# The first layer of two mixtures of experts, its products cut into halves of 64 weight columns

### What is the reference?

```python
N, D, E, F = (2304, 512, 8, 1024)          # tokens, width, experts, hidden width
scores = np.where(mask, scale * q @ k.T, -1e9)
x = softmax(scores) @ v                    # 4 batches, 8 heads, 576 tokens, 64 wide
# a mixture: each token goes to its best expert e, up to a capacity
h = np.maximum(x_e @ w1[e], 0.0)           # 512 -> 1024, the first layer
y = h @ w2[e]                              # 1024 -> 512, the second layer
out[token] = gate[token] * y
# the second mixture takes the tokens with x @ w_skip > 0, and adds x to its output
```

### Which lines change?

Each product of 128 columns of weights becomes two of 64 columns. They write the lower and the upper 64 partitions of the same PSUM region and stream the same `xT`, all 128 columns of it (`n` keeps its default). The row steps stay outside the halves: lower half, upper half, next row step.

```diff
-                def hidden(js, slot):
+                def hidden(js, slot, n=P):
+
                     for j in js:
                         for c in range(DC):
-                            last = mm(hTp[j // 4][:, j % 4, :], w1s[slot][:, c, j * P:(j + 1) * P], xT[:, c, :],
-                                      start=(c == 0), stop=(c == DC - 1))
+                            for a in (0, P // 2):
+                                last = mm(hTp[j // 4][a:a + P // 2, j % 4, 0:n], w1s[slot][:, c, j * P + a:j * P + a + P // 2],
+                                          xT[:, c, 0:n], start=(c == 0), stop=(c == DC - 1))
                         if j % 4 == 3:
                             last.then_inc(p.h_ready, 1)
```

### What does the profiler show before the change?

The page is one execution under the profiler, slowest core; times in us unless marked ns, Lnnn a source line. Parts: engine busy times, 40 slices in busy tenths (PEclk is TensorE's granted clock), DMA queues, the critical chain, the costliest instruction groups (busy, mean ns, idle before and its releaser), DMA issues.

```text
span 661.8 us, 16469 instructions
## 1 busy us (share of the span) xinstructions
PE 642.2 (97%) x5360; PEld 561.3 (85%) x5361; DVE 370.6 (56%) x1033; ACT 268.5 (41%) x657; POOL 214.9 (32%) x336
## 2 busy tenths in 40 slices
PE   7999999999999999999999999999999999999997
PEld 6788777777778888999888889987889998999996
DVE  4887998997887533377444366335611561411144
ACT  4676666666652122255221144224121542321142
POOL 6654457457340322232222223221212321121112
PEclk7999999999999999999999999999999999999999
DMA  7845747536321658113511078850482789411101
GB/s 245 216 160 169 263 152 225 185 122 198 113 75 52 173 182 311 33 39 105 222 32 32 32 285 323 348 222 35 149 326 66 301 327 370 160 48 48 32 18 35
DMA packets 30621, 106.38 MB, mean 161 GB/s; under 512 B 7214, under 2 KB 7726, under 8 KB 28017
## 3 DMA queue, kind: packets, MB, share of 16 engines
q1 hardware_dynamic: 20512, 81.55, 34.8%
q0 software_dynamic: 8912, 22.36, 10.2%
q10 hardware_dynamic: 1152, 1.87, 0.9%
HBM read 83.96 MB, written 28.63 MB: 170 GB/s over the span
## 4 chain that ended last, share of the span: by engine, by line
PE 82%; DVE 7%; DMA 4%; issue 3%; POOL 2%; ACT 1%; ACTq 0%; POOLq 0%; DVEq 0%
PE ps L1567 32%; PE ps L1575 25%; PE ps L1472 6%; PE ps L1416 5%; PE ps L1447 4%; PE ps L1479 3%; DVE negmax L827 2%; DMA rows<-queue 2%; PE ps L1539 2%; PE ps L1407 2%; PE ps L1545 1%; PE ps L1440 1%; PE ps L1553 1%; DMA queue<-pad 1%; ACT probs L1242 1%
## 5 line engine op out<-in xcount | busy, mean ns | idle before, releaser
L1567 PE MATMUL ps<-xT,w 128*128 128x128 f32 x1344 | 159.5, 276 | 1.2 <-issue 1.0
L1567 PEld LDWEIGHTS ps<-xT,w 128*128 128x128 f32 x1344 | 155.2, 192 | 5.0 <-issue 3.0
L1575 PE MATMUL ps<-w_hi,hT_hi 128*128 128x512 f32 x256 | 104.6, 409 | 1.2 <-DVE hT_lo L1096 1.2
L1575 PE MATMUL ps<-w_lo,hT_hi 128*128 128x512 f32 x256 | 100.3, 392 | 0.0
L1575 PE MATMUL ps<-w_hi,hT_lo 128*128 128x512 f32 x256 | 99.9, 390 | 0.0
L1242 ACT ACTIVATE probs<-ps,negmax 128x128 f32<-128x128 f32 (+3 forms) x128 | 66.1, 525 | 50.6 <-DVE negmax L827 50.5
L1567 PE MATMUL ps<-xT,w_last 128*128 128x128 f32 x704 | 86.3, 277 | 0.0
L1567 PEld LDWEIGHTS ps<-xT,w_last 128*128 128x128 f32 x704 | 82.3, 192 | 3.0 <-issue 2.2
L1308 ACT ACTIVATE hT_hi<-ps 128x512 fp32r<-128x512 f32 x64 | 38.0, 593 | 115.1 <-PE ps L1567 115.1
L1096 DVE SCALAR_TENSOR_TENSOR hT_lo<-ps,hT_hi 128x512 fp32r<-128x512 f32 x64 | 44.2, 691 | 63.2 <-ACT hT_hi L1308 60.3
L544 POOL DMA_INDIRECT out<-xs,idxo x32 | 37.4, 1168 | 110.7 <-DVE xs L1129 103.2
(11 more groups left out here) (190 smaller groups left out, 964.7 us busy)
## 6 DMA issues: line engine op xcount, KB each, us to landing
w2all<-in_moe_w SPq DMA_DIRECT2D x10, 2048.0 KB, 13.3
w<-in_moe_w SPq DMA_DIRECT2D x7, 2048.0 KB, 8.3
rows<-queue POOLq DMA_DIRECT2D x36, 257.0 KB, 3.0
w2all<-in_moe_w SPq DMA_DIRECT2D x16, 512.0 KB, 6.9
w<-in_moe_w SPq DMA_DIRECT2D x12, 512.0 KB, 4.7
w_last<-in_moe_w SPq DMA_DIRECT2D x3, 2048.0 KB, 9.2
vn<-in_v SPq DMA_DIRECT2D x16, 320.0 KB, 3.1
out<-pad SPq DMA_DIRECT2D x4, 1152.0 KB, 7.8
```

What stands on the lines that cost most here:

```text
L1567: last = mm(hTp[j // 4][:, j % 4, :], w1s[slot][:, c, j * P:(j + 1) * P], xT[:, c, :], start=(c == 0), stop=(c == DC - 1))
L1575: last = mm(yp, h_[:, j, :].bitcast(f32r), w_[:, j, :].bitcast(f32r), start=(j + n == 0), stop=(j == FC - 1 and n == 2))
```

### How fast was the old version?

| what | value |
|---|---|
| this execution's time / its span | 663.4 us / 661.8 us |
| TensorE busy (PE), matmul records | 642.2 us (97%), 5360 |
| weight loads (PEld) | 561.3 us (85%), 5361 |
| VectorE / ScalarE / GpSimd busy | 370.6 / 268.5 / 214.9 us |
| granted TensorE clock, mean | 0.994 |
| chain that ended last | PE 82%; L1567 (first layer) 32%, L1575 (second layer) 25% |
| L1567, matmul records | 1344 + 704 = 2048, busy 159.5 + 86.3 us |
| L1567, mean of one matmul / of one weight load | 276 to 277 ns / 192 ns |
| L1553 (chunk logits), matmul records | 136, eight for each of 17 tiles |

### What was predicted before the run?

The prediction took TensorE, busy 97% of the span, as the bound. It summed 663.8 + 13 (first-mixture boundaries) + 3.7 (second) - 5.5 (cheaper pairs) = 675 us, 670 with the larger gain, and forecast 674 us, range 664.5 to 683.

### Faster or slower?

New time over old: 1.0196, so slower.

The changed kernel takes 676.21 us (675.46 to 678.17), against 663.76 us before (662.78 to 664.08): ratio 1.0196, 95% interval 1.0179 to 1.0212. It is 12.5 us slower. The forecast was 674 us, range 664.5 to 683.

What follows compares the result with a forecast made beforehand.

Steps and rivals of the forecast that it cites:

- the array runs empty at each change of width: TensorE, between full and narrow groups: next group starts only 70 ns before the last one's modelled end, not some 250.
- 95 ns for entering a group of 64-column products and 149 ns for leaving it: First layer's narrow groups on TensorE: the extra cost of each entry and each exit over today.
- Little gain in the products: First layer's 2048 full-width records: pairs at 109 ns make each 2.7 ns cheaper, 5.5 us in all.
- the work per full-width record is set by its 128 streamed columns: First layer on TensorE: streamed columns set a full-width record's work, 111.7 ns each in the second mixture.
- 13 us forecast for the boundaries: First mixture: transposes, chunk logits and added logits cut the layer in four; about 0.78 us a tile, times 17.
- the 5.5 us of gain: First layer, both mixtures: 2048 records each cheaper by 2.7 ns as pairs of halves; 10 us at 53.3 ns.
- next to no idle time to hide this in: TensorE, busy 97% of the span, cannot hide the costs of entering and leaving narrow groups.
- 3.7 us forecast for the boundaries: Second mixture: one narrow group a tile costs 0.245 us at entry and exit, times 15.
- a stall of the instruction supply: TensorE at the loops' jumps back, with twice as many instructions for this layer: time up to 683 us or so.
- The rival, 656 us by cheaper pairs without drains,: Drains don't occur for 64-column groups or hide the shorter weight load: 656 us; chance of faster 0.13.

Runs made afterwards that it cites:

- its repeat: The changed kernel run once more without further edits, as partner of the run with 128 semaphore increments: 676.81 us against 663.24 for the kernel before, ratio 1.021.

### Why was the prediction right?

The direction and the size held: 676.2 us against 674 forecast, a loss of 12.5 us against 10.2. The mechanism that carried it, the cost of changing the width of the weights between 128 and 64 columns, is shown; in detail several terms of the sum were mis-sized or missing and offset each other, so the closeness of the total is partly luck.

- **Main cause, as forecast: the array runs empty at each change of width.** The forecast took 95 ns for entering a group of 64-column products and 149 ns for leaving it. Measured, in starts of records: entry 230 to 318 ns behind the second layer and 109 to 203 ns behind transposes (88 and 94 more); on leaving, the next product starts 203 ns after the last narrow one, where the next pair would have followed after 102 ns. That is some 100 more and not 149: the forecast took narrow products to start evenly 54.5 ns apart, but they start as pairs, 6 to 7 ns apart and then 102 to 103. Another 50 ns a group are paid behind the entry, where the second pair starts 153 ns after the first. Together they give the forecast's sum a group, by luck. The weight loads show why: the first load of the new width starts 200 ns after the last product of the old one did, instead of alongside it. Two runs separate this from the number of records. With every other 128-column block of the second mixture in halves, half of that mixture's narrow records but four groups a tile, the kernel took 678.9 us against 662.5; with that whole mixture in halves, one group a tile, it took 668.5. With the added logits of the changed kernel in halves too, which takes two changes a tile away and adds instructions, it took 668.4 us instead of 676.2.

- **Little gain in the products, as forecast, but for another reason.** A pair of halves takes 109 ns and a full record 111.7, as read from the attention's narrow products. The step "the work per full-width record is set by its 128 streamed columns" was wrong: with 64 columns streamed, a full-width record still takes 111 ns (and 112 with nine), a pair of halves 61. The full record is bounded by its weight load, the pair by the streaming, and with 128 streamed columns the two happen to be nearly equal. The halves do run side by side: with the row steps of one half put ahead of the other's, the records that start a tile alone are 109 ns apart, though half as wide.

- **First mixture: 13 us forecast for the boundaries, less half of the 5.5 us of gain, so about 10; 8 measured.** With halves there alone the kernel took 670.7 us against 662.5, and the first mixture lengthened by 8.0 us. A steady tile went from 14.46 to 15.07 us, 0.61, where the forecast has 0.78 - 0.17 = 0.61. Times 16 such tiles this would be 9.8 us; "next to no idle time to hide this in" was the weak step, since five waits of the kernel before became shorter or went (0.1 to 0.6 us each from start to start, some 1.6 us together). That the steady tile came out to 0.01 us is luck too: the late second records of full groups behind narrow ones (133 ns in place of 31 in the added logits, some 50 ns in each group of transposes, together 0.2 us a tile) were not in the sum, and against them the group behind the 32-column logits had its second record late before the change already (214 ns, now 153), so its boundaries cost less than forecast.

- **Second mixture: 3.7 us forecast for the boundaries, less 2.6, so about 1; some 5 to 6 measured.** With halves there alone the kernel took 668.5 us against 662.5. Its boundaries are as small as forecast: with only the first four blocks of a tile in halves it took 665.3 against 663.9, and where waits and clock are taken out of the trace with that mixture alone in halves, some 1.3 us are left. What was missing in the sum is a stop of TensorE before one tile, 1.3 to 2.3 us in four traces; a row load that came up to 1 us late in some, with a longer wait of some 0.5 us behind it; and in two traces a stretch at the lower clock behind such idle time (a mean of 0.59 and 0.64 over 4 us), which cost 1.6 to 1.7 us (the changed kernel's first-layer products behind its stop took 8.87 us, in its repeat 7.21). The prediction had a stall of the instruction supply as a way to 683 us, not in the sum. With 128 more instructions ahead in TensorE's program the stop shrank from 2.3 to 0.84 us, which supports that reading; it is not proved, since in two traces the stop's end doesn't match the end of an instruction fetch.

- **The rival, 656 us by cheaper pairs without drains,** failed on its condition that the changes of width cost nothing: between groups of 64 and of 128 columns the next product starts 203 ns after the last, as between 32 and 128 columns before (202 to 205).

### What carries over to other kernels?

Before cutting a product into column halves, compare one full record's pitch (start to start) with a pair's at the number of columns that you stream: here 112 and 109 ns at 128 columns, so next to nothing to gain, but 111 and 61 at 64, where the weight load and not the streaming was the bound. Count the changes of weight width, not the products: each narrow group between full ones costs 0.2 to 0.3 us here, so keep one width in a stretch and give small products in between the width of their neighbours. Judge such a change from start to start across group boundaries, since the group's busy time fell while the kernel slowed.

### What did the runs show that was not expected?

- A full-width fp32 record with 9 streamed columns follows the last after 112 ns, as one with 128 does.
- A pair of 64-column fp32 records with 64 streamed columns takes 61 ns, little over half.
- The first pair behind a change of width is followed by the second after 153 ns, not 102; in a full group of the first layer behind a narrow one the second record comes after 213 ns in place of 112.
- With four steps of one half ahead of four of the other, the two halves still overlap for the most part: a mean of 66 ns a record in the second mixture (8.41 us for 128), between 54.5 and 109.
- With 128 semaphore increments put ahead in TensorE's program, its first product came 18.8 us later, and the second mixture became 2.8 us shorter, 1.5 of them by the stop before its fifth tile.
- In two traces the granted clock fell towards the lower level right behind idle time of TensorE (means of 0.59 and 0.64 over 4 us); in another, with a stop of 2.31 us, it didn't.
